# Seam to the feed-forward stage: order and queues of the token and weight loads, and order of the first products

## The edit

SyncE issues the token tiles 0 and 2, waits until all three tiles have landed, and issues the two late weight pieces behind that. ScalarE waits for the last scatter too and issues tile 1. In step 0, TensorE does the eight products with the high part of the tokens first, each pair as soon as that high part is ready, and then the four with the low part; all other steps keep their order. Two warming products follow the transposes of the first chunk.

```diff
         sp.wait_ge(own["y_scattered"], own["jobs_of"](sp, PH - 1) * 16)
         settled(sp, cst)
+        for i in (0, 2):
+            sp.dma_start(x_sb[:, i], dram["x"][P * i:P * i + P]).then_inc(tile_loaded[i], 16)
         for i in range(CT):
-            sp.dma_start(x_sb[:, i], dram["x"][P * i:P * i + P]).then_inc(tile_loaded[i], 16)
+            sp.wait_ge(tile_loaded[i], 16)
         for n in range(EARLY, PAIRS):
             sp.dma_start(ffn["raw"][:, n * 1024:n * 1024 + 1024], dram["w_ffn"][n]).then_inc(cst["w_loaded"], 16)
         sp.wait_ge(xt_ready, KD)
...
+        act.wait_ge(own["y_scattered"], own["jobs_of"](act, PH - 1) * 16)
+        settled(act, cst)
+        act.dma_start(x_sb[:, 1], dram["x"][P:2 * P]).then_inc(tile_loaded[1], 16)
         for k in range(KD):
             xt_part(0, 0, k, first_xt[k])
         run_steps(act, step, LAG)
...
             n = 0
-            for k in range(KD):
-                if isinstance(t.s, int) and t.s == 0:
-                    pe.wait_ge(xt_lo_ready, k + 1)
-                at = k * F2 + t.f * P
-                for a, b in (("lo", xt_hi), ("hi", xt_lo), ("hi", xt_hi)):
-                    m = nc.tensor.matmul(ps_h[t.f % HB][:, 0:C], ffn[a][:, at:at + P], b[:, t.par, k],
-                                         start=(n == 0), stop=(n == 3 * KD - 1))
-                    n += 1
+            first = isinstance(t.s, int) and t.s == 0
+            whole = (("lo", xt_hi), ("hi", xt_lo), ("hi", xt_hi))
+            for terms in ((("lo", xt_hi), ("hi", xt_hi)), (("hi", xt_lo),)) if first else (whole,):
+                for k in range(KD):
+                    if first:
+                        pe.wait_ge(xt_hi_ready if len(terms) == 2 else xt_lo_ready, k + 1)
+                    at = k * F2 + t.f * P
+                    for a, b in terms:
+                        m = nc.tensor.matmul(ps_h[t.f % HB][:, 0:C], ffn[a][:, at:at + P], b[:, t.par, k],
+                                             start=(n == 0), stop=(n == 3 * KD - 1))
+                        n += 1
             m.then_inc(h_ready, 1)
...
                 m = nc.tensor.transpose(first_xt[k][:, P * i:P * i + P], x_sb[:, i, P * k:P * k + P], ident)
                 if i == CT - 1:
                     m.then_inc(xt_ready, 1)
+        keep_warm(nc, ps_h[HB - 1], cst, 2)
         run_steps(pe, step, LAG)
```

## The program it belongs to

```python
def reference(q, k, v, moe..., w_in, w_out):
    x = attention(q, k, v)                # (4, 8, 576, 64): causal window of 128, ALiBi bias
    x = x.transpose(...).reshape(2304, 512)
    # mixture of experts: tokens with x @ w_skip > 0 go to one of 8 experts (512 -> 1024 -> 512)
    out[do_compute] = x + gate * (relu(x @ w1[e]) @ w2[e])
    # feed-forward stage
    h = out @ w_in                        # 2304x512 @ 512x2048
    sp = log1p(exp(min(h, 20)))           # h itself above 20
    g = h * tanh(sp)
    return g @ w_out                      # 2304x2048 @ 2048x512
```

## Where the time went without the edit

| what | value |
|---|---|
| device time, median of 3 runs | 786.31 us (786.19 to 787.09) |
| profiled execution's own time | 789.58 us |
| its span in the profile | 787.8 us |
| TensorE busy | 769.2 us (98% of the span) |
| VectorE busy | 516.1 us (66%) |
| ScalarE busy | 365.2 us (46%) |
| mean granted TensorE clock | 0.991 |
| DMA traffic | 78.22 MB, mean 99 GB/s |

### One profiled run, no edit

One profiled execution on the slowest core, in us unless ns is written; L12 is line 12 of the kernel. 1 busy time (PEld: TensorE's weight loads), 2 busy tenths in 40 slices (PEclk: granted clock), 3 DMA queues, 4 the chain that ended last, 5 costly groups with the idle time before them and its releaser, 6 DMA issues.

```text
span 787.8 us, 13736 instructions
## 1 busy us (share of the span) xinstructions
PE 769.2 (98%) x4662; PEld 589.0 (75%) x4662; DVE 516.1 (66%) x1135; ACT 365.2 (46%) x882; POOL 110.8 (14%) x255
## 2 busy tenths in 40 slices
PE   8999999998999999998999999999999999999998
PEld 4788888877333333338898999989888989989896
DVE  3667676774111111345999888888878888888886
ACT  4677777730101010441665555555454545545444
POOL 3555555511111021000000000000000000000000
PEclk9999999997999999999999999999999999999999
DMA  6666889712878176004001100010110001001001
GB/s 223 185 189 194 288 264 279 223 31 53 336 266 318 40 275 229 9 15 139 1 1 41 41 0 20 23 41 1 41 41 0 7 33 40 0 0 41 1 1 40
DMA packets 52763, 78.22 MB, mean 99 GB/s; under 512 B 24515, under 2 KB 25667, under 8 KB 52672
## 3 DMA queue, kind: packets, MB, share of 16 engines
q1 hardware_dynamic: 51088, 72.43, 27.9%
q0 software_dynamic: 1600, 4.85, 1.7%
HBM read 65.53 MB, written 12.56 MB: 99 GB/s over the span
## 4 chain that ended last, share of the span: by engine, by line
PE 89%; DVE 5%; ACT 2%; issue 2%; DMA 2%; SPq 1%; POOL 0%; DVEq 0%; ACTq 0%; POOLq 0%
PE ps_y L1392 16%; PE ps_xt L1375 12%; PE ps_ht L1375 12%; PE ps_y L1082 9%; PE ps_h L1064 9%; PE ps_h L1392 8%; PE ps_out_t L537 5%; PE ps_probs_t L520 4%; PE ps_scores L509 4%; PE ps_x L548 3%; PE ps_scores L495 2%; DVE h_sb L974 1%; PE ps_y L88 1%; PE ps_ht L1071 1%; PE ps_h L1361 1%
## 5 line engine op out<-in xcount | busy, mean ns | idle before, releaser
L1264 ACT ACTIVATE u_sb<-u_sb 128x384 f32<-128x384 f32 x96 | 50.6, 527 | 106.7 <-DVE u_sb L1312 106.7
L1268 ACT ACTIVATE r_sb<-n_sb,all_consts 128x384 f32<-128x384 f32 x96 | 59.2, 617 | 85.3 <-DVE n_sb L1328 85.3
L368 ACT ACTIVATE probs<-ps_scores,neg_max 128x256 f32<-128x256 f32 (+2 forms) x160 | 66.5, 426 | 30.0 <-DVE neg_max L409 30.0
L1392 PE MATMUL ps_y<-ffn_lo,g_hi 128*128 128x512 f32 x192 | 76.7, 399 | 0.0
L1392 PE MATMUL ps_y<-ffn_hi,g_lo 128*128 128x512 f32 x192 | 76.0, 396 | 0.0
L1392 PE MATMUL ps_y<-ffn_hi,g_hi 128*128 128x512 f32 x192 | 75.8, 395 | 0.0
L409 DVE TENSOR_REDUCE neg_max<-ps_scores 128x1 f32<-128x256 f32 (+2 forms) x160 | 48.7, 362 | 34.2 <-PE ps_scores L509 34.1
L1375 PE MATMUL ps_xt<-xt_hi,ffn_lo 128*128 128x384 f32 x192 | 66.9, 348 | 0.8 <-DVE xt_lo L1303 0.8
L1340 DVE SCALAR_TENSOR_TENSOR u_sb<-n_sb,r_sb 128x384 f32<-128x384 f32 x96 | 53.7, 560 | 19.0 <-ACT r_sb L1270 19.0
L1375 PE MATMUL ps_ht<-xt_hi,ffn_lo 128*128 128x384 f32 x192 | 66.1, 344 | 0.0
L1375 PE MATMUL ps_xt<-xt_hi,ffn_hi 128*128 128x384 f32 x192 | 65.5, 341 | 0.0
(11 more groups left out here) (173 smaller groups left out, 1638.3 us busy)
## 6 DMA issues: line engine op xcount, KB each, us to landing
experts_even<-in_w SPq DMA_DIRECT2D x8, 2048.0 KB, 11.1
w_sb<-in_w SPq DMA_DIRECT2D x8, 2048.0 KB, 11.6
ffn_raw<-in_w_ffn SPq DMA_DIRECT2D x16, 512.0 KB, 5.7
q_raw<-in_qT SPq DMA_DIRECT2D x16, 288.0 KB, 3.8
k_raw<-in_kT SPq DMA_DIRECT2D x16, 288.0 KB, 4.5
v_sb<-in_v SPq DMA_DIRECT2D x16, 256.0 KB, 2.7
tokens<-x_out SPq DMA_DIRECT2D x64, 64.0 KB, 3.8
x_sb<-tokens SPq DMA_DIRECT2D x5, 768.0 KB, 4.4
```

The costliest lines, as they stand in the source:

```text
L368: nc.scalar.activation(probs[0:n, r, h, 0:w], ps_scores[t.ring][0:n, h, 0:w], ACT.Exp, bias=neg_max[0:n, r, h:h + 1], scale=-1.0, accum_ou ...
L1264: nc.scalar.activation(u_sb[:, t.r], u_sb[:, t.r], ACT.Exp).then_inc(u_ready, 1)
L1268: nc.scalar.activation(r_sb[:, t.r], n_sb[:, t.f % NB], ACT.Ln, bias=cst["two"]).then_inc(ln_ready, 1)
L1392: m = nc.tensor.matmul(ps_o[i][:, :], a[:, t.r, P * i:P * i + P], ffn[b][:, at:at + D], start=(t.f == 0 and n == 0), stop=(t.f == FT - 1 a ...
```

## Forecast, written ahead of the run

The prediction took TensorE to be short of data at the seam, about 356 to 379 us. Gains of 1.9 + 2.1 = 4.0 us, taken as 3.7, gave 782.6 us, range 781.4 to 784.4.

## On the chip

Run time stayed within half a per cent, down by 0.16%.

| | kernel before | changed kernel |
|---|---|---|
| device time, median of 20 runs | 787.02 us (785.79 to 789.07) | 785.90 us (784.64 to 787.10) |
| ratio, with its 95% interval | | 0.9984 (0.9976 to 0.9991) |
| profiled execution's own time | 789.58 us | 786.63 us |
| its span in the profile | 787.8 us | 784.8 us |
| TensorE busy in the profile | 769.2 us | 768.2 us |

The change makes the kernel 1.1 us faster (between 0.7 and 1.9 us by the interval, times 787), where 3.7 us were forecast. The two profiles differ by 3.0 us, and that is where the trouble lies: the profiled execution of before took 2.6 us more than its kernel's median, that of the changed kernel 0.7 us more.

The account below looks back on a forecast made before the run.

Parts of the forecast that it names:

- What bounds the kernel there: At the seam, about 356 to 379 us, TensorE lacks data; busy from 380 us, so gains should reach the end.
- The third tile: At the seam, tiles landing by about 363.4 us start the first copy to xt_hi near 363.8, not 365.74: 1.9 us gained.
- shared bandwidth: At the third tile's landing, two late weight pieces (1 MB) share the core's about 390 GB/s with the tiles.
- The clock and the first hidden tile: First xt_hi copy to first hidden tile's end: 4.95 to about 2.85 us, full clock expected; 2.1 us gained, 0.6 if it falls.
- The sum: Over the seam, 1.9 + 2.1 = 4.0 us gained, taken as 3.7 since the clock may still fall.
- The warming products: At the seam, two more warming products, 0.18 us each, fit under the first copy.
- The slower way: Behind the seam, weights and next tokens, queued later, hold ScalarE at the first late piece about 6 us: 788 us; slower 0.02.

Follow-up runs that it names:

- a second comparison: The changed kernel, unedited, run again beside the kernel before: median 786.06 us, ratio 0.9980 (0.9969 to 0.9992).

## Looking back

### Why the prediction missed the size

**The result in one sentence.** The change brings 1.1 us (787.02 to 785.90 us, ratio 0.9984, interval 0.9976 to 0.9991) because it lets the first chunk's third token tile be used some 0.7 to 1.0 us sooner and the first hidden tile follow 0.4 us faster. 3.7 us were forecast, mainly since the one profile of the kernel before showed an execution that was slower than usual at this very place (the seam, where the feed-forward stage begins): its clock had fallen there, which made twelve products 1.4 us longer than in two later traces of the same kernel.

**What bounds the kernel there: right.** The forecast said that TensorE is short of data at the seam, full from 380 us on, and that all the seam gives back reaches the end. From the first output product to the end, all traces took 409.1 to 409.3 us, with and without the change.

**The third tile: the wait was real, the term too large.** The forecast took 1.9 us from letting the tiles go ahead of the late weights: landed by 363.4 us, and ScalarE's first copy of the transposed tokens, to `xt_hi`, near 363.8 us. From VectorE's last scaling in the expert stage to the first copy to `xt_hi`, three traces of the unchanged kernel took 10.27, 9.04 and 10.00 us (mean 9.8), and two of the changed kernel 8.74 and 8.82 us: 1.0 us. The forecast used the longest of the three for before. In the changed kernel SyncE waited for the tiles 3.2 us behind its last issue, to about 364.0 us, just as the transposes of the first two tiles ended. And the forecast left out what TensorE does ahead of the copy: its 20 warming products ran until 363.17 us, the transposes of the first two tiles until 364.1 us, and the twelve of all three took 1.2 us, so the copy started at 364.46 us and would not have started sooner with the third tile in at 363.4 us. In the profile of before the first transpose started at 362.76 us, so that even there no landing could have brought the copy ahead of about 364.0 us (an estimate: that start and 1.2 us). With only the loads changed the ratio to before was 0.9984, with only one tile moved to ScalarE's queue 0.9987, and with only the weights held back 0.9985. So either half brings nearly the whole gain, since with either the third tile comes within 0.3 us of when TensorE is ready for it, and the forecast's account, in which shared bandwidth alone delayed the tile, was not shown: with the weights still sent at once, the tile was not late either. The Trainium skill, page "DMA: Bandwidth & Descriptors", section "Issuing engines are not separate DMA queues", says that issuing from several engines saves only the issue time, which here is about 0.5 us (three issues in 1.29 us, two in 0.82); the trace with the one tile moved came out 1.0 us shorter than the mean of before's three, within the spread of 1.2 us that those have among themselves, so it neither confirms the page nor speaks clearly against it.

**The clock and the first hidden tile: the step that failed.** The forecast took 2.1 us from the stretch between the first copy to `xt_hi` and the end of the first hidden tile, 4.95 us to 2.85 us, most of it because the products would run at full clock instead of half. In the first profile the granted clock was 0.58 from 366 to 370 us and twelve products took 3.82 us. In two further traces of the same kernel it was 1.00, and the twelve took 2.40 us in both. The stretch is then 3.56 us already without the change, and 3.18 with it: 0.4 us, the worth of the new order less what the two added warming products cost (3.05 us without them). Of the 1.7 us that are missing, 1.4 are the fall of the clock, which the usual execution doesn't have, and 0.3 are the forecast's 2.85 us against the measured 3.18. What a fall of the clock at the seam costs was measured by cutting the warming products ahead of it from 20 to 4: the clock was 0.50 for 10 us, the stretch 5.38 us, and the kernel about 1.6 us slower (ratio 1.0020, interval 1.0009 to 1.0031; 2.0 us by the medians). Its whole seam was as long as in the first profile of before (23.04 against 23.20 us), so the usual execution of before, which is faster, has no such seam. The Trainium skill, page "TensorE: Matmul & The Clock Gate", section "Part 1: The HAM clock gate", says that activity releases a throttle which is the default; the trace agrees as to direction, 0.50 after 5.5 us in which TensorE waited for the tiles, and 1.00 where its products run on. Why the clock fell in one execution in which TensorE was idle for 1.5 and 0.8 us, and not in another of the same kernel with 1.3 and 0.8 us, nor in one with 1.9 and 0.3 us (the kernel with only the products' order changed), no run here settles.

**The sum.** From the last scaling to the first output product the two full-clock traces of before took 20.56 and 21.52 us, the two of the changed kernel 19.88 and 19.96 us: 1.1 us less in the mean. With the third tile of all three traces of before it is 1.0 + 0.4 = 1.4 us. The 20 runs gave 1.1 us, and a second comparison 1.1 us by the medians and 1.6 us by its ratio (0.9980). Of 121 executions of before, 12 had a mean clock of 0.991, as the first profile had, with a median of 789.09 us against 786.98 us for the 89 with 0.995 or more; where in the execution their clock fell is known only for the traced ones.

**The sign that was there.** The profiled execution took 789.58 us, and the three measured runs 786.19 to 787.09 us. It was 2.5 us beyond the slowest of them, more than any tile or clock term in the sum. The gap was in the table, and the forecast priced the change on that execution's rows without asking where its 3.3 us over the median were. Such a gap is only a warning: the second traced execution of before took 789.25 us with a usual seam, and had its surplus ahead of it. What marked the seam in the first was the granted clock of 0.58.

**The warming products: mis-sized, without effect.** The forecast had them at 0.18 us each; a float32 one is two instructions and 0.365 us. The two delay the first product by about 0.2 us, and without them the time was the same within the noise (785.77 us).

**The slower way: not seen.** The forecast's way to a slower end was the late weights and the next tokens holding ScalarE. ScalarE's first late piece ran at 377.37 us before and 374.30 us after, 3.07 us sooner, as all else did between these two traces, with no wait for the weights.

**What is left at the seam.** The 7.96 us from the first hidden tile to the first output product are a chain through VectorE and ScalarE, the same in all kernels that keep VectorE's order. Taking the second step's minimum while VectorE waits for ScalarE in the first one, and the low part of the first step's result ahead of the third step's minimum, cut it to 6.93 us, and the kernel (without the two added warming products) to 785.10 us, ratio 0.9968 to before.

### What to carry to other kernels

Before pricing a change on one profile, compare the profiled execution's own time with the measured median: a surplus of the size of the gain you expect can mean that the rows hold something that most executions don't. Look for it in the very stretch that you change (here a low granted clock), since it can also lie elsewhere, and take a second trace. When you bring an input in sooner, ask what else holds the engine until then: here its own warming products did. Price a step from several traces where it depends on when a transfer lands, and keep to the steps that repeat to 0.01 us (here the compute chains) for what a reorder is worth. Where an engine waits in a chain at a stage's start, look for work of the next step that can fill its wait.

### What the runs showed of the hardware that was not expected

- The landing of the same third tile, in the same order of transfers, took 3.54, 4.06, 4.50, 4.78 and 5.10 us in the chains of five traces, and 3.30 us in the one trace in which nothing was sent behind it.
- The compute steps repeat almost exactly: the chain from the first hidden tile to the first output product took 7.96 or 7.97 us in all twelve traces of kernels with the same order of VectorE's work.
- With 4 instead of 20 warming products the granted clock was 0.94 from 360 to 362 us, while TensorE waited, and 0.50 from 362 to 372 us, when its transposes and products had begun.
- With one of the first three tiles issued by ScalarE, TensorE began the first tile's transposes 7.53 to 7.68 us after the last `y_sb` (six traces), against 7.28 or 7.29 us with all three on SyncE's queue (six traces with 20 warming products). That the first tile lands later when two queues share the transfers would explain it; no run isolates it.
